# TensorE's order in a unit of the attention: masks and turns between the values and the scores

## The edit

In a step TensorE now does values, masks, turns, scores, turned output and then the pooled work. The masks of a unit stand right before its turns and scores instead of at the end of the step before. ScalarE copies the value sums of a unit behind the copy of its turned scores instead of behind the pooled exponentials. VectorE's `shift` is split in two: the maximum (`top`) goes before the reciprocal of the pooled sums, the subtraction stays behind it.

```diff
@@ TensorE
-            masks(2)
             turn_pooled(0)
             last = UNITS - 1
             for i in range(UNITS - 2):
                 weigh(i)
+                masks(i + 2)
+                turn(i + 1)
                 score(i + 2)
-                turn(i + 1)
                 turn_out(i)
                 weigh_pooled(i)
                 sum_values(i + 2)
                 score_pooled(i + 2)
                 turn_pooled(i + 1)
-                if i + 3 < UNITS:
-                    masks(i + 3)
@@ ScalarE
             exps_pooled(1, range(4))
-            copy_values(1)
...
                 if i + 1 < UNITS:
                     copy_turned(i + 1)
+                    copy_values(i + 1)
...
                     exps_pooled(i + 2, range(4))
-                    copy_values(i + 2)
@@ VectorE
-            def shift(u):
+            def top(u):
                 scores = s_ps[:, :, 0:PAIRS * KW].rearrange("p h (a k) -> p h a k", k=KW)
                 dve.wait_ge(scored, u + 1)
                 vec.tensor_reduce(nmax..., scores, AX.X, ALU.max, negate=True).then_inc(maxed, 1)
+            def shift(u):
+                scores = s_ps[:, :, 0:PAIRS * KW].rearrange("p h (a k) -> p h a k", k=KW)
                 dve.wait_ge(maxed, u + 1)
...
+            top(0)
             shift(0)
             top_pooled(0)
+            top(1)
             shift(1)
...
                 normalise(i)
+                top(i + 2)
                 inverse_pooled(i + 1)
                 shift(i + 2)
                 add_levels(i)
```

## What the kernel has to compute

```python
def sm_attn(qq, kk, vv):                      # softmax(scale * q k^T) v
    ...
q_d, k_d, v_d = means over 4 neighbouring tokens          # 144 tokens
out_d = sm_attn(q_d, k_d, v_d)
mask = np.abs(pos[:, None] - pos[None, :]) < 4
out_local = softmax(where(mask, scale * q k^T, -1e9)) v   # 576 tokens
x = np.repeat(out_d, 4, axis=2) + out_local               # B, H, S, D = 4, 8, 576, 64
x = (sigmoid(x @ w_gate) * (x @ w_val)) @ w_out           # 2304 tokens, 512 -> 1536 -> 512
h = x @ w_in                                              # 512 -> 2048
return (h * sigmoid(1.702 * h)) @ w_out2                  # 2048 -> 512
```

## The kernel as it stood

| | |
|---|---|
| median of 3 runs | 905.04 us (902.8 to 905.09) |
| profiled execution | 904.76 us, span 903.0 us |
| TensorE busy | 889.5 us (98%) |
| GpSimd, VectorE, ScalarE busy | 695.5, 523.2, 481.6 us |
| 70 to 80 us: TensorE, GpSimd busy | 9.94, 9.31 of 10 us |
| 80 to 90 us: TensorE, GpSimd busy | 8.79, 9.25 of 10 us |
| 90 to 100 us: TensorE busy, granted clock | 7.53 of 10 us, 0.83 |

### Its profile

The page is one execution under the profiler, slowest core; times in us unless marked ns, Lnnn a source line. Parts: engine busy times, 40 slices in busy tenths (PEclk is TensorE's granted clock), DMA queues, the critical chain, the costliest instruction groups (busy, mean ns, idle before and its releaser), DMA issues.

```text
span 903.0 us, 17597 instructions
## 1 busy us (share of the span) xinstructions
PE 889.5 (98%) x6566; PEld 832.2 (92%) x6566; DVE 523.2 (58%) x960; ACT 481.6 (53%) x964; POOL 695.5 (77%) x547
## 2 busy tenths in 40 slices
PE   8999899999999999999999999999999999999998
PEld 6777799999999999999989899999999998989897
DVE  5767545555555555566665555555666666565665
ACT  5777655455445554464555454554555564545441
POOL 5779689999778999778887669998778886565631
PEclk9999999999999999999999999999999999999999
DMA  8776112222222222221212122422222121232111
GB/s 326 253 221 212 53 47 70 71 71 70 70 71 71 70 71 71 70 71 55 86 47 94 48 71 71 140 71 70 71 70 71 58 83 47 94 117 75 43 46 71
DMA packets 26580, 80.39 MB, mean 89 GB/s; under 512 B 2944, under 2 KB 2944, under 8 KB 26496
## 3 DMA queue, kind: packets, MB, share of 16 engines
q1 hardware_dynamic: 26496, 79.28, 27.3%
HBM read 74.55 MB, written 4.72 MB: 88 GB/s over the span
## 4 chain that ended last, share of the span: by engine, by line
PE 97%; issue 1%; DMA 1%; ACT 1%; DVE 0%; SPq 0%
PE o_ps L403 39%; PE d_ps L416 7%; PE d_ps L413 7%; PE d_ps L415 7%; PE s_ps L413 6%; PE s_ps L416 6%; PE s_ps L415 6%; PE t_ps L416 3%; PE t_ps L415 3%; PE t_ps L413 3%; PE o_ps L376 1%; PE o_ps L396 1%; PE t_ps L349 1%; PE t_ps L388 1%; PE d_ps L328 1%; PE d_ps L336 1%
## 5 line engine op out<-in xcount | busy, mean ns | idle before, releaser
L1148 DVE TENSOR_TENSOR att<-o_ps,att 128x512 f32<-128x512 f32 (+1 forms) x246 | 153.1, 625 | 100.3 <-PE o_ps L403 100.3
L1341 POOL TENSOR_TENSOR w_lo<-w_sum,w_hi 128x1024 fp32r<-128x1024 f32 x60 | 144.4, 2407 | 40.5 <-ACT w_hi L709 40.5
L1336 POOL TENSOR_TENSOR w_lo<-w_raw,w_hi 128x768 fp32r<-128x768 f32 x60 | 110.9, 1848 | 51.9 <-ACT w_hi L705 51.9
L1354 POOL TENSOR_TENSOR v_lo<-v_raw,v_hi 128x1024 fp32r<-128x1024 f32 x42 | 101.0, 2406 | 26.9 <-ACT v_hi L713 26.4
L413 PE MATMUL d_ps<-xs_hi,w_hi 128*128 128x384 f32 x360 | 120.6, 335 | 0.0
L416 PE MATMUL d_ps<-xs_hi,w_lo 128*128 128x384 f32 x360 | 120.6, 335 | 0.0
L415 PE MATMUL d_ps<-xs_lo,w_hi 128*128 128x384 f32 x360 | 120.4, 334 | 0.0
L1315 POOL TENSOR_TENSOR w_sum<-w_raw 128x256 f32<-128x256 f32 x120 | 88.8, 740 | 33.9 <-PE t_ps L416 26.8
L403 PE MATMUL o_ps<-v_hi,g_lo 128*128 128x512 f32 x288 | 113.0, 392 | 0.0
L403 PE MATMUL o_ps<-v_lo,g_hi 128*128 128x512 f32 x288 | 112.9, 392 | 0.0
L403 PE MATMUL o_ps<-v_hi,g_hi 128*128 128x512 f32 x288 | 112.0, 389 | 0.0
(11 more groups left out here) (120 smaller groups left out, 2049.8 us busy)
## 6 DMA issues: line engine op xcount, KB each, us to landing
v_raw<-in_w_out_dram SPq DMA_DIRECT2D x42, 512.0 KB, 3.5
w_raw<-in_w_gate_val_dram SPq DMA_DIRECT2D x36, 512.0 KB, 3.5
w_raw<-in_w_in_dram SPq DMA_DIRECT2D x24, 512.0 KB, 3.5
vw<-in_v_win_dram SPq DMA_DIRECT2D x16, 390.0 KB, 4.6
vt<-in_v_tok_dram SPq DMA_DIRECT2D x16, 320.0 KB, 4.6
qk<-in_q_t_dram SPq DMA_DIRECT2D x16, 288.0 KB, 4.1
qk<-in_k_t_dram SPq DMA_DIRECT2D x16, 288.0 KB, 5.1
out_dram<-att SPq DMA_DIRECT2D x18, 256.0 KB, 4.3
```

Of the source, the lines that this page charges most:

```text
L1148: vec.tensor_tensor(part, value, part, ALU.add).then_inc(y_added, 1)
L1336: gp.tensor_tensor(w_lo[b % 2][:, A11:A22 + 1, :], w_raw[b % 2][:, R11:R22 + 1, :], w_hi[b % 2][:, A11:A22 + 1, :], ALU.subtract).then_inc ...
L1341: gp.tensor_tensor(w_lo[b % 2][:, S1:S4 + 1, :], w_sum[b % 2][:, S1:S4 + 1, :], w_hi[b % 2][:, S1:S4 + 1, :], ALU.subtract).then_inc(ws_re ...
L1354: gp.tensor_tensor(v_lo[k % 2][:, :, :], v_raw[k % 2][:, :, :], v_hi[k % 2][:, :, :], ALU.subtract).then_inc(v_ready, 1)
```

## Measured

The edit hardly moved the run time (-0.43%).

The changed kernel takes 900.38 us (median of 6 runs, 897.98 to 901.88) against 904.44 us for the kernel before (median of 6, 902.8 to 905.09): ratio 0.9957, 95% interval 0.9941 to 0.9973.

What follows compares the result with a forecast made beforehand. The prediction took TensorE to bound the attention, the only part changed: 0.8 us from 13 steady units and about 0.3 us from the first, together -1.1 us, turn 905.0 into 903.9 us, range 901.5 to 906.3.

Steps and rivals of the forecast that it cites:

- The kernel's unit in the attention: Attention, steady unit: 6.05 us, of which 5.99 us is TensorE's own work and 0.06 us a wait; no new wait appears.
- GpSimd's product of the pooled weights: Attention: later reciprocal moves its end from 57.14 to near 57.9; TensorE turns it at 58.38, leaving about 0.4 us slack.
- The way to the slower side that had been named: Attention: GpSimd's product overruns its 0.4 us in some six units by 0.5 us each; about 908 us; slower chance 0.14.
- ScalarE's copy of the value sums: Attention: moved behind the turned scores' copy, which ends 0.34 us earlier; 0.06 us in 13 units, about 0.3 in the first.
- The long stops will stay: Attention, TensorE: three stops, longest 2.47 us, inside runs of equal matmuls without semaphore waits, were expected to stay.

## Review

### Why the prediction was wrong, step by step

**The kernel's unit in the attention: right.** The forecast had TensorE as the engine that sets the time of a unit, 6.05 us of it, with 0.06 us of waiting. The changed kernel's unit takes 6.03 us without a wait, and no new wait came. GpSimd's product of the pooled weights kept its slack: it ended at 62.55 us, and TensorE turned it at 62.99, 0.44 us later, where 0.4 had been forecast. The timeline of the changed kernel shows both, and the reciprocal that VectorE does later now:

```profile
61.41 1.14 POOL L1314 TENSOR_TENSOR pd<-pd,small 72x576 f32<-72x576 f32 x1 [0.96 <-DVE small L994]
...
62.99 0.72 PE L361 MATMUL t_ps<-ident,pd 72*128 72x72 f32 x8
```

The way to the slower side that had been named, GpSimd running out of slack, didn't happen.

**ScalarE's copy of the value sums: wrong.** The forecast said that moving this copy of 0.36 us behind the copy of the turned scores would end the latter 0.34 us earlier and take the 0.06 us away, 0.8 us in 13 units, and 0.3 us in the first. The copy of the turned scores starts when TensorE has finished the turns, and the value sums were being copied while it did so. With ScalarE's and VectorE's new orders alone the kernel took 903.94 us, ratio 1.0 (0.999 to 1.0011), and the wait in a unit was 0.05 us still: the copy started 0.04 us after the last turn, as in the kernel before. The steady unit's gain of 0.02 us comes from TensorE's order, and is 0.3 us in 13 units. So the forecast had the sign right by luck: nearly all of its 1.1 us came from a step that gained nothing.

**The long stops will stay: wrong, and this is the step that failed.** The forecast saw three stops of up to 2.47 us inside runs of equal matmuls, took them as given, and left them out of the sum. They are waits for the next 16 KB of TensorE's code, a block of 256 instructions, and their length hangs on how fast the block ahead is used up. In the old order the values and the scores, 192 small instructions in 1.45 us, stood side by side, and the blocks ahead of the two longest stops ran out in 4.17 and 4.38 us; with the turns between, the same numbers of instructions last 4.98 and 5.23 us. Measured from start to start, the gaps behind them shrink from 2.1 and 2.7 us to 1.7 us at most, and in the profiled run of the changed kernel to 1.15 us and none. In that run stops and what follows them are 5.7 of the 6.8 us gained.

**What follows a stop: left out too.** In the kernel before, the granted clock fell from 2.4 to 1.2 GHz just behind the stop of 2.47 us (0.83 of full over the stretch of 90 to 100 us), and the turns, turned output and `weigh_pooled` took 3.71 us instead of 2.34: 1.4 us lost. Three other kernels with the old order had it behind two of their stops. With the turns in between the clock didn't fall in the attention of any profiled run, and by the mean clock of each run in 3 of 33 in all; in the kernel before it fell in most of 62 runs. The Trainium skill, "TensorE: Matmul & The Clock Gate", Part 1, has the clock gate at half while the engine has been idle and at full once it is busy; the traces agree as to the two levels and the idle time ahead of each fall, but not every stop brought one (the one of 1.90 us in the kernel before did not).

**The main cause.** The change is faster because TensorE's turns now stand between the values and the scores, which stretches the code blocks and so shortens TensorE's stops for code, and keeps its clock up. TensorE's order alone took 900.4 us, ratio 0.9959 (0.9945 to 0.9974), the whole of the full change's 0.9957; the turns alone moved in between took 900.4 us, 0.9966 (0.9949 to 0.9984). Beside them the kernel before took 903.95 and 905.0 us. That the stops belong to blocks of code is shown by 28 extra instructions at the start of the kernel before: the stops stayed at instruction numbers that are 193 above a multiple of 256, the two long ones at 1,729 and 3,777, where shorter ones had been, and so came 28 instructions earlier in the work. The rival, that the changed places of the data loads let the code through, fell: loads of q and k issued later in the kernel before gave ratio 1.0008 (0.9996 to 1.002), and loads issued together in the changed kernel left 0.9953 (0.9938 to 0.9968). Data traffic does lengthen a stop: with the attention's loads cut short the kernel before took 899.53 us, 4.65 us less, and the changed one 897.67 us. The gain has two parts. Among runs in which the clock never fell, the kernel before took 902.2 us (median of 12) and the changed one 900.4 (median of 6), so about 2 us of the 4 are shorter stops; the rest goes with the falls of the clock, each of which made the kernel before about 1.7 us longer (902.2, 903.9 and 905.7 us with none, one and two). This split compares runs of one kernel with each other, and no run forced the clock either way.

**What stays open.** Three things. What decides when a packet of code starts wasn't found: behind the start of the block from instruction 3,777 it was 4.7 us in the kernel before and 2.5 in the changed one. So a short block doesn't always bring a stop, and in the changed kernel a block of 4.33 us (from 3,265) had none behind it. In three kernels of the old order the two gaps were 2.11 and 2.68 us to the hundredth, though the packets of code landed at different distances ahead; what rounds them so wasn't found either. And the new order was measured with the block boundaries in one set of places only; whether it keeps its gain with the code shifted is not shown.

### What to carry to other kernels

A gap inside a run of equal instructions, put down to "issue", isn't noise to be left out of a sum: number the engine's instructions, and if the gaps lie multiples of 256 apart they may be waits for code, which an order can lengthen or shorten. Where tiny matmuls make a stretch that uses up a block of 256 instructions in about 4 us, try longer instructions between the dense groups, even if the steady unit doesn't get shorter. Each run's granted clock, and not only the profiled run's, tells how often the stops also cost the clock. And before counting a copy as delayed by its neighbour on the engine, look at when its own input is ready.

### What the runs showed of the hardware

- TensorE's code came in 16 KB packets, one for each 256 instructions, and resuming after a stop took 1.2 to 1.5 us from the end of the packet. In the attention, before and after the change, a packet started 0.4 to 4.7 us after TensorE had begun the block ahead of the one that it brought; in the feed-forward part, where a block lasts over 20 us, there was no stop.
- With light loads and 0.29 of the DMA engines busy from 40 to 50 us, a stop of 1.08 us was left, and with 0.22 from 80 to 90 us one of 1.37 us: a stop for code doesn't need full queues.
- In profiled runs of the old order the granted clock halved behind stops of 1.90, 2.13, 2.47 and 2.56 us, in one run not behind that of 1.90 us; in profiled runs of the new order, whose longest stop was 1.49 us, it stayed at 1.00 through the attention.
